# A recurrent first stage whose tile results come out with tokens as rows

**Profile.** The page is one execution under the profiler, slowest core; times in us unless marked ns, Lnnn a source line. Parts: engine busy times, 40 slices in busy tenths (PEclk is TensorE's granted clock), DMA queues, the critical chain, the costliest instruction groups (busy, mean ns, idle before and its releaser), DMA issues. The chain is left out here.

```text
span 385.3 us, 7526 instructions
## 1 busy us (share of the span) xinstructions
PE 355.7 (92%) x2920; PEld 308.3 (80%) x2920; DVE 207.4 (54%) x439; ACT 168.4 (44%) x377; POOL 68.1 (18%) x79
## 2 busy tenths in 40 slices
PE   8979699998788999999977988999999999999996
PEld 3668577787676988988855878979899899899896
DVE  4976968765479778687887543641121321132122
ACT  7377364544467677476666433431111111111110
POOL 4353545430001111000543340000000000000000
PEclk9998799999999999999998999999999999999999
DMA  7962335300604133030342110000000100010001
GB/s 220 269 203 70 110 111 141 106 2 1 165 0 125 43 75 91 2 74 10 84 111 73 43 62 0 2 1 3 0 2 0 68 2 0 2 68 2 0 0 70
DMA packets 12067, 23.19 MB, mean 60 GB/s; under 512 B 1504, under 2 KB 8416, under 8 KB 12032
## 3 DMA queue, kind: packets, MB, share of 16 engines
q1 hardware_dynamic: 10832, 19.22, 17.7%
q10 hardware_dynamic: 864, 1.97, 1.7%
q0 software_dynamic: 336, 1.51, 1.4%
HBM read 17.59 MB, written 1.97 MB: 51 GB/s over the span
## 5 line engine op out<-in xcount | busy, mean ns | idle before, releaser
L1572 PE MATMUL psS<-w_ch_hi,rT_lo 128*128 128x320 f32 x144 | 44.5, 309 | 0.0
L1572 PE MATMUL psS<-w_ch_lo,rT_hi 128*128 128x320 f32 x144 | 44.4, 309 | 0.0
L1572 PE MATMUL psS<-w_ch_hi,rT_hi 128*128 128x320 f32 x144 | 44.3, 308 | 0.0
L1271 DVE SCALAR_TENSOR_TENSOR rT_lo<-psB,rT_hi 128x512 fp32r<-128x512 f32 x18 | 12.5, 692 | 49.1 <-ACT rT_hi L908 49.1
L1271 DVE SCALAR_TENSOR_TENSOR rT_lo<-psBcell,rT_hi 128x512 fp32r<-128x512 f32 x18 | 12.5, 692 | 47.3 <-ACT rT_hi L908 47.3
L822 ACT ACTIVATE pr<-psS,negmax 128x768 f32<-128x768 f32 (+5 forms) x48 | 30.1, 638 | 12.7 <-issue 8.7
L908 ACT ACTIVATE rT_hi<-psBcell 128x512 fp32r<-128x512 f32 x18 | 10.8, 599 | 52.1 <-PE psBcell L1282 52.1
L908 ACT ACTIVATE rT_hi<-psB 128x512 fp32r<-128x512 f32 x18 | 10.8, 599 | 50.6 <-PE psB L1282 50.6
L1282 PE MATMUL psS<-ks,qs 128*128 128x512 f32 (+3 forms) x128 | 30.1, 361 | 0.0
L1141 DVE TENSOR_REDUCE negmax<-psS 128x1 f32<-128x768 f32 (+5 forms) x48 | 27.5, 616 | 4.2 <-PE psS L1467 4.2
L1572 PEld LDWEIGHTS psS<-w_ch_hi,rT_hi 128*128 128x128 f32 x144 | 27.0, 188 | 1.3
(11 more groups left out here) (305 smaller groups left out, 910.9 us busy)
## 6 DMA issues: line engine op xcount, KB each, us to landing
kq<-in_k_q SPq DMA_DIRECT2D x24, 160.0 KB
ks<-ks SPq DMA_DIRECT2D x8, 384.0 KB, 4.3
vone<-in_v SPq DMA_DIRECT2D x12, 164.0 KB
sig<-in_og ACTq DMA_DIRECT2D x6, 320.0 KB, 7.4
knat<-in_kn SPq DMA_DIRECT2D x12, 160.0 KB
raw<-in_w_ch SPq DMA_DIRECT2D x6, 320.0 KB, 2.9
out_x<-fin SPq DMA_DIRECT2D x12, 160.0 KB, 1.9
raw<-in_w_tok SPq DMA_DIRECT2D x4, 384.0 KB, 4.1
```

Of the source, the lines that this page charges most:

```text
L1271: nc.vector.scalar_tensor_tensor(rT[t % RR][1][:, :], ps[:, :], 0.0, as_f32(rT[t % RR][0][:, :]), ALU.max, ALU.subtract).then_inc(free(key ...
L1572: last = nc.tensor.matmul(ps[:, 512 * (a % 2):512 * (a % 2) + D], lw, rw, start=(m == 0 and j == 0), stop=(m == CM - 1 and j == 2))
```

**Starting point.**

- time of the profiled execution: 387.18 us
- span in the profile: 385.3 us
- PE busy: 355.7 us (92%)
- DVE busy: 207.4 us (54%)
- ACT busy: 168.4 us (44%)
- POOL busy: 68.1 us (18%)

**Task.**

```python
m_new = max(f_gate[t] + m, i_gate[t])
f_stab, i_stab = exp(f_gate[t] + m - m_new), exp(i_gate[t] - m_new)
C = f_stab * C + i_stab * outer(v[t], k[t])
n = f_stab * n + i_stab * k[t]
y[t] = sigmoid(o_gate[t]) * (C @ q[t]) / max(abs(n @ q[t]), 1)
```

**Change tried.**

`cell` is turned round: the decayed scores and queries are now the stationary operand, and a result of 128 tokens by 8 heads of 41 columns comes out with tokens as rows, in one bank, alternating between two. For the state's share each pair of heads is one product with all 128 rows, against a widened copy of the state (`cwide`) that is zero off the two heads' blocks and that ScalarE fills (`widen_state`). `back` and `y_evac` are gone, and the loop has 14 rounds. The sigmoid is taken as a tanh: sig = (1 + tanh(o/2)) / 2, the half going into the divisor. The gates come in with two broadcast transfers in place of six, and their chain runs in six parts of 128 tokens. The o_gate transfers go from ScalarE's queue to SyncE's. Dummy products: 24 ahead of the loop (30 before) and 2 after scores 1 (3 each after scores 0 and 1). On VectorE `xT_lo` goes ahead of `weigh_values`, and `state_step` behind `normalise`. Two projections of values move behind the first two attention scores.

```diff
-WARM_UP = 30
-KEEP_UP = 3
+WARM_UP = 24
+KEEP_UP = 2
...
-        tail = {NT - 1: v0[0:1], NT: v0[1:3] + [k0], NT + 1: [v0[3], k1, q0], NT + 2: [q1] + v0[4:]}
+        tail = {NT - 1: v0[0:2], NT: [k0, k1, q0, q1], NT + 1: v0[2:4]}
+        late_v = v0[4:]
...
-        for t in range(NT + 3):
+        for t in range(NT + 2):
             if t < NT:
                 order.append(("scores", t))
-            if B < t + 1 < NT:
+            if B <= t + 1 < NT:
                 order.append(("egrow", t + 1))
+            if t >= 2:
+                order.append(("xT", t - 2))
+            if t + 1 < NT:
+                order.append(("expo", t + 1))
             if 1 <= t <= NT:
                 order.append(("cell", t - 1))
                 if t - 1 < NS:
                     order.append(("state", t - 1))
-            if t + 1 < NT:
-                order.append(("expo", t + 1))
-            if t + 1 == B:
-                order.append(("egrow", t + 1))
-            if 2 <= t <= NT + 1:
-                order.append(("back", t - 2))
-            if t >= 3:
-                order.append(("xT", t - 3))
             order += tail.get(t, [])
...
-        order += [("att", 0), ("att", 1)]
+        order += [("att", 0), ("att", 1)] + late_v
...
             elif kind == "cell":
-                take(key, ("B4",))
+                take(key, ("B4", "B5"))
...
-            elif kind == "back":
-                take(key, ("B6",))
...
-        GATE_PARTS = [(0, P), (P, 2 * P), (2 * P, 4 * P), (4 * P, S)]
-        CHAIN_A = {0: 2, 3: 3}
-        CHAIN_B = {1: 2, 4: 3}
+        CHAIN_A = {2 * c - 4: c for c in range(2, CHUNKS)}
+        CHAIN_B = {2 * c - 3: c for c in range(2, CHUNKS)}
...
-            for k_ in range(3):
-                sp.dma_start(fgs[BH * k_:BH * (k_ + 1), :], fg).then_inc(gates_in, 16)
-                sp.dma_start(brel[BH * k_:BH * (k_ + 1), :], ig).then_inc(gates_in, 16)
+            sp.dma_start(fgs[:, :], fg.unsqueeze(0).to_broadcast([3, BH, S])).then_inc(gates_in, 16)
...
+                nc.scalar.activation(sig[:, part, :], sig[:, part, :], ACT.Tanh, scale=0.5).then_inc(sig_ok, 1)
+
+            act.dma_start(brel[:, :], ig.unsqueeze(0).to_broadcast([3, BH, S])).then_inc(gates_in, 16)
...
-            def y_evac(t):
-                after_pe(act, ("cell", t))
...
+            def widen_state(t):
+
+                after_read(act, ("state", t))
...
+                for half in range(2):
+                    rows = slice(HALF * half, HALF * (half + 1))
+                    last = nc.scalar.activation(cwide[t % RC][rows, :, half, :], by_pair(cst[t % RC])[rows, :, :], ACT.Copy)
+                last.then_inc(wide_ok, 1)
...
             def cell(t):
 
-                claim(("cell", t))
-
-                def to(half, a):
-                    rows, col = slice(HALF * (a % 2), HALF * (a % 2 + 1)), 512 * half + P * (a // 2)
-                    return ps_cell[rows, col:col + P]
-
+                ps = claim(("cell", t))
+                by_half = ps[:, 0:VW].rearrange("p (f a c) -> p f a c", f=2, a=PAIRS)
                 if t >= B:
-                    after_read(pe, ("state", t - B))
+                    pe.wait_ge(wide_ok, t - B + 1)
                     pe.wait_ge(qg_ok, t - B + 1)
                     for a in range(PAIRS):
-                        for half in range(2):
-                            rows = slice(HALF * half, HALF * (half + 1))
-                            nc.tensor.matmul(to(half, a), cst[(t - B) % RC][rows, HD1 * a:HD1 * a + HALF],
-                                             qg[t % 2][rows, a, :], start=(a < 2), stop=True, skip_group_check=True)
-                else:
-                    pe.wait_ge(pads_zero, NPADS)
+                        nc.tensor.matmul(by_half[:, :, a, :], qg[t % 2][:, a, :], cwide[(t - B) % RC][:, a, :, :],
+                                         start=(a == 0), stop=True, skip_group_check=True)
                 after_read(pe, ("scores", t))
-                for half in range(2):
-                    for a in range(PAIRS):
-                        h = PAIRS * half + a
-                        last = nc.tensor.matmul(to(half, a), vone[t % RA][:, HD1 * h:HD1 * h + HALF],
-                                                prb[t % 2][:, h, :], start=(t < B and a < 2), stop=True,
-                                                skip_group_check=True)
+                for h in range(H):
+                    cols = slice(HD1 * h, HD1 * (h + 1))
+                    last = nc.tensor.matmul(ps[:, cols], prb[t % 2][:, h, :], vone[t % RA][:, cols],
+                                            start=(t < B and h == 0), stop=True, skip_group_check=True)
                 last.then_inc(full(("cell", t)), 1)
...
-            for t in range(NT + 3):
+            for t in range(NT + 2):
                 if t < NT:
                     numerators(t)
-                    if t < NS:
-                        weigh_values(t)
-                if 1 <= t <= NS:
-                    state_step(t - 1)
+                if t >= 2:
+                    xT_lo(t - 2)
+                if t < NS:
+                    weigh_values(t)
...
-                if t > NT:
-                    xT_lo(t - 3)
-                if 2 <= t <= NT + 1:
-                    normalise(t - 2)
-                if 3 <= t <= NT:
-                    xT_lo(t - 3)
+                if 1 <= t <= NT:
+                    normalise(t - 1)
+                if 1 <= t <= NS:
+                    state_step(t - 1)
...
-                    if key[1] < B:
+                    if key[1] == 1:
                         for _ in range(KEEP_UP):
```

More of the change, by code:

```diff
@@ L33 @@
 HD1 = HD + 1
-BLK = HALF + HD
-WARM_UP = 30
-KEEP_UP = 3
+WARM_UP = 24
+KEEP_UP = 2
 NEG = -1.0e30
@@ L133, in mlstm_moe_mixer @@
         main.at(0)
-        KW, VW, CW = H * HD + HALF - HD, H * HD1 + HALF - HD1, PAIRS * HD1 + HALF - HD1
+        KW, VW, CW = H * HD + HALF - HD, H * HD1, PAIRS * HD1
         kq, knat, vone = [], [], []
@@ L154, in mlstm_moe_mixer @@
         cst = [main(f"cst{r}", [P, CW]) for r in range(RC)]
+        cwide = [main(f"cwide{r}", [P, PAIRS, 2, HD1]) for r in range(RC)]
         ctmp = [main(f"ctmp{r}", [P, PAIRS * HD1]) for r in range(2)]
-        yT = [main(f"yT{r}", [P, PAIRS, P]) for r in range(2)]
         dn = main("dn", [P, 3, H])
@@ L425, in mlstm_moe_mixer @@
         OG_ORDER = [0, 3, 1, 4, 2, 5]
-        OG_EARLY = 2
+        TANH_AT = {0: 0, 1: 1, 2: 2, 4: 3, 6: 4, 8: 5}
+        OG_LOAD_AT = {1: (0, 1), 3: (2, 3), 6: (4, 5)}
         og_in = [sem(f"og_in{r}") for r in range(OP)]
@@ L445, in mlstm_moe_mixer @@
         xn_ok = sem("xn_ok")
+        wide_ok = sem("wide_ok")
         xd_ok = sem("xd_ok")
@@ L472, in mlstm_moe_mixer @@
         NCONST = 4
-        NPADS = 2 * RA + RC
+        NPADS = RA + RC
         DMAS_TILE = 4
@@ L486, in mlstm_moe_mixer @@
             piece_at.setdefault(XT_LAST + 1 + (j - N_TOK) * (NU + 2 - XT_LAST) // (NPIECE - N_TOK), []).append(j)
-        SIG_AT = 2
-        GATE_PARTS = [(0, P), (P, 2 * P), (2 * P, 4 * P), (4 * P, S)]
-        CHAIN_A = {0: 2, 3: 3}
-        CHAIN_B = {1: 2, 4: 3}
-        FIRST_CUT = {1: 2, 4: 3}
-        SECOND_CUT = {2: 2, 5: 3}
-        first_at = {3 + 2 * j: j for j in range(N_FIRST)}
+        CHAIN_A = {2 * c - 4: c for c in range(2, CHUNKS)}
+        CHAIN_B = {2 * c - 3: c for c in range(2, CHUNKS)}
+        FIRST_CUT = {2 * c - 3: c for c in range(2, CHUNKS)}
+        SECOND_CUT = {2 * c - 2: c for c in range(2, CHUNKS)}
+        first_at = {7: 0, 9: 1, 10: 2, 11: 3}
         sp_pieces = [[]] + [list(range(N_FIRST + RW * f, N_FIRST + RW * (f + 1))) for f in range(3)]
@@ L498, in mlstm_moe_mixer, with chunk @@
         sp_pieces.append(list(range(N_FIRST + 3 * RW, NPIECE)))
-        def part_of(c):
-            return next(k_ for k_, (lo, hi) in enumerate(GATE_PARTS) if hi > c * P)
+        def chunk(c):
+            return slice(c * P, (c + 1) * P)
         def as_f32(ap):
@@ L572, in _ @@
                 load_kv(t)
+                for j in OG_LOAD_AT.get(t, ()):
+                    part = slice(OG_ORDER[j] * NT // OP, (OG_ORDER[j] + 1) * NT // OP)
+                    sp.dma_start(sig[:, part, :], og[:, part, :]).then_inc(og_in[j], 16)
             for f in range(PHASES):
@@ L627, in _ @@
                 nc.gpsimd.memset(knat[r][:, H * HD:KW], 0.0).then_inc(pads_zero, 1)
-                nc.gpsimd.memset(vone[r][:, H * HD1:VW], 0.0).then_inc(pads_zero, 1)
-            for z in cst:
-                nc.gpsimd.memset(z[:, PAIRS * HD1:CW], 0.0).then_inc(pads_zero, 1)
             def gate_left(part):
-                cols = slice(*GATE_PARTS[part])
+                cols = chunk(part)
                 pool.wait_ge(cut_ok, 2 * part - 1)
@@ L642, in _ @@
             pool.wait_ge(parts_ok, 1)
-            for r in range(2, RA):
-                nc.gpsimd.memset(kq[r][:, :, :, :], 0.0).then_inc(kq_zero[r], 1)
```

(95 more changed lines are left out.)

**Estimate beforehand.** TensorE was taken to set the pace in the middle of the first stage, with two other places not bound by it. The terms -2 - 3.4 - 1.5 - 2.5 + 4 = -5.4 us gave 384 us, between 376 and 393 us.

**Outcome.** The edit cost 0.91% of the run time.

The changed kernel took 391.64 us (median of seven runs, 389.65 to 395.02) beside 389.25 us for the kernel before on the same chip: a ratio of 1.0091, 95% interval 1.0057 to 1.0125. It is slower by 3.5 us at that ratio, where 384 us had been forecast. Some executions of a kernel show a lower granted clock and take longer: the ratios here leave them out and are not quotients of the medians shown (the two medians differ by 2.4 us), and the profile of the run with the gates in three transfers is of such an execution, at 0.85. The profiled execution took 389.65 us, its span is 387.8 us (385.3 before), so the two profiles differ by 2.5 us.

A forecast was written before the change was run, and what follows sets the result against it.

The forecast's parts named there:

- TensorE's work per tile: First stage: new `cell` 2.1 us a tile against 2.29 us for old `cell` and `back`, about -2 us over 12 tiles.
- the lower bound: New `cell`: 0.04 us per instruction, from a row with 41 columns and half the array, giving 0.9 us a tile.
- strongest way to a slower kernel: Loading 128 f32 weight columns in `cell` isn't hidden: 0.9 us more per tile, 11 us in all, 395 us; slower had 0.19.
- The wait of 3.4 us for the bank shared with the turning back: Between 40 and 50 us, TensorE's wait on VectorE's division goes with the shared bank: -3.4 us.
- the 1.5 us that the forecast hoped to get back: Between 40 and 50 us: of 3.4 us of clock lost, perhaps 1.5 us returns as the preceding pauses shrink.
- the loop's end: 90 to 100 us: a shorter last-tile chain and two projections filling idle time win 2.5 of 2.9 us.
- A charge of 4 us: First eight rounds: VectorE carries a gate chain part in each, six parts in place of four: +4 us.

**Why the prediction was wrong.**

The main cause: the change put two costs in, and together they outweighed what it won. One is a turned cell that holds TensorE 2.75 us per tile, where the old one with its turning back held it 1.88 us; the other is a first load of the gates that made the first scores start 3.19 us later. The measured 391.64 us lies inside the stated range of 376 to 393 us, but slower and not faster than before. With the two taken out again the changed kernel took 381.09 us beside 388.87 us for the kernel before (ratio 0.9793), where the change as it was stood at 1.0091. Each taken out alone gave about 5 us back by the ratios: 0.996 with the gates loaded by three transfers of 16 rows in place of one, 0.9963 with the turned cell's stationary operands in halves of 64 columns.

**The term that was mis-sized: TensorE's work per tile.** The forecast bounded the new cell between 0.9 and 3.2 us a tile and took the middle, 2.1 us, for a gain of 2 us over 12 tiles. By the timeline the cell takes 2.75 us from start to start, against 1.52 us for the old one and 0.36 us for turning it back: 0.87 us more per tile. Between the scores of tile 0 and of tile 11 stand ten cells, eight of them with a state, and before the change nine turnings back: about 8.5 us more of TensorE's time (2.75 x 8 + 1.86 x 2 after; 1.52 x 8 + 0.92 x 2 + 0.36 x 9 before). Both sides of the difference were mis-sized. The new cell was put 0.65 us too low. The old one was put 0.41 us too high, at 2.29 us, because lengths were added that overlap on TensorE, where the starts give 1.88 us.

An instruction with 128 f32 weight columns took 115 ns with 41 moving columns and 114 ns with 82; one with 64 weight columns and 41 moving ones took 37 ns, and it was the wrong neighbour for the lower bound. That loading isn't hidden is what the forecast named as its strongest way to a slower kernel, with 0.9 us more per tile and 395 us (its own terms make 397 us, as the 2 us of gain were still counted). It was the mechanism. That its 0.9 us is so near the measured 0.87 us is luck, since 3.2 and 2.29 us were both some 0.4 us too high. It should have been the likeliest case: the bound came from products that are as wide as the new ones, the middle from nothing. The Trainium skill (TensorE: Matmul & The Clock Gate, LDWEIGHTS) puts a load at P/1.2 ns for P columns, which gives an estimate of 107 ns for 128, and (Weight-path perf modes) says that the fast load is off for FP32. The trace agrees with the first, with 115 and 114 ns; the fast load itself was not tested for these products.

**The term that was missing: the start.** The forecast spoke of the loop and its end and gave the new transfers of the gates no price. They landed late: the first scan began at 8.66 us in place of 6.70, and TensorE, done with 24 dummy products at 8.8 us, stood still for 4 us. Its granted clock was then 0.50, and the way from the first exponent to the first score took 2.62 us in place of 1.40. That is the whole of the 3.19 us by which the scores of tile 0 came late: 1.96 + 1.22. With 36 dummy products in place of 24 the pause was 1.6 us, the clock stayed at 1.00, and the way took 1.40 us again. With transfers of 16 rows the scan began at 5.00 us, though the queues were the same. The Trainium skill (DMA: Bandwidth & Descriptors, Rules for kernel authors) says that a leading repeat of c copies keeps a transfer on at most c of the 16 DMA engines; here c is 3, and the runs agree with it, as the first scan began 3.66 us earlier when the repeat was taken apart. No view here shows the engines one by one.

**What was right, and what was larger than forecast.** The wait of 3.4 us for the bank shared with the turning back is gone, as forecast, and another of 1.8 us for the gates' parts with it. The low clock behind these two waits cost more than the 1.5 us that the forecast hoped to get back: the same products took 6.09 and 6.95 us after the waits (28.31 to 34.40 and 44.52 to 51.47 us) and 4.51 us where the clock was 1.00 (70.59 to 75.10), 4.0 us in all. The changed kernel ran these rounds at 1.00. So 9.2 us were won, against 8.5 us more work of TensorE and 3.4 us of new waits, and with smaller items, such as four dummy products fewer, the eleven rounds took 69.5 us in place of 68.5.

**What was right in number only: the loop's end.** It got 1.93 us shorter, for 2.5 us forecast, of which a part was to come from the shorter chain of the last tile. But TensorE still idles 4.03 us there, 4.37 before. The two projections, 2.0 us of work, were moved out of this stretch, and they fill a pause of 1.58 us in the attention stage; from its first product to the end of the span it took only 0.2 us longer.

**What was wrong in sign: VectorE.** A charge of 4 us was put on its smaller but more frequent parts of the gate chain. In the kernel before, six parts alone made the eleven rounds 1.6 us shorter, and the clock stayed at 1.00 where it had fallen. What did appear is a wait of TensorE for the gated tile, 5.9 us in twelve pieces; the transposes now come one round earlier behind the division, which fits it. While the cell is long the chain behind this wait hides in part. With the cell 1.22 us shorter the waits were 12.5 us, and of the 11.6 us that TensorE was spared in the eleven rounds 4.7 us came through. Most of the added wait is VectorE's gating multiplication, which took up to 2.10 us in place of 0.49 us and ended each time just behind an instruction of GpSimd.

How the loop's regained time splits between the unshared bank, the six parts of the gate chain and the moved transposes was not parted by a run. That the clock held at 1.00 with six parts and the bank still shared shows that the bank is not the only cause.

**What to carry to other kernels.**

When operands are swapped so that a small result comes out the right way round, count the weight columns that each product loads, and price them by a row of the same type and the full width: an instruction that moved 41 columns behind 128 columns of f32 weights cost 115 ns, three times what it cost behind 64 columns; cut into two halves of 64 columns the same work took half the time. Price the old side from start to start, since lengths in a timeline of TensorE overlap. A load folded into fewer transfers is a change of its own: look at what its outermost dimension is, and at what TensorE does until it lands. A saved wait is only worth what the next wait leaves of it: of 11.6 us of TensorE's work taken out of the rounds 4.7 us came through.

**What the runs showed of the hardware.**

Twice as many instructions with half the weight columns were faster: 32 of 64 columns took 0.90 us (28 ns each) where 16 of 128 took 1.84 us (115 ns each). The Trainium skill (TensorEngine Tiling (Array Packing), Key Properties) says that different tiles can load weights and multiply in parallel. The times agree with that for two halves that share their rows and differ in their columns: by the P/1.2 of TensorE: Matmul & The Clock Gate (LDWEIGHTS) in the Trainium skill, 64 columns would take 53 ns one after the other and half of it two at a time, an estimate. The Trainium skill (TensorE: Matmul & The Clock Gate, The mechanism) lets a load overlap with products only where the row groups differ; here the measured 28 ns decide for an overlap between column halves, though no run shows it apart from a faster load.

TensorE's clock went to 0.50 after 4 us without work at the start and stayed at 1.00 where the pause was 1.6 us. In the attention stage, the granted clock between 205 and 215 us was 0.90 before, 0.83 after the change and 0.68 with six parts of the gate chain, an edit of the first stage alone. That a shift of some us at its beginning moves the pauses there, and by them the total, is an inference from these three. The kernel before, with no edit at all, took 385.88 to 389.96 us over 24 executions, at mean clocks of 0.991 to 0.978. This is why the first stage was read by its own moments.

A multiplication of 128x320 on VectorE took 0.49 us in nine of the twelve rounds of the changed kernel, and longer in three, each time ending 0.35 to 0.36 us behind the end of an instruction of GpSimd: in the two longest, 1.08 us, it ran from 64.50 to 65.58 us with GpSimd at work until 65.23, and from 71.75 to 72.83 us with GpSimd at work until 72.47. Beside a smaller addition of GpSimd that began with it (37.57 to 38.56 us) it took its 0.49 us (37.55 to 38.04).
